# Attention masks from twelve bit rows a head, inverse row sums spread by a transfer, and a new order of four engines' programs, in a fused attention and mixture-of-experts kernel

## The chip, the cores and the metric

The kernel runs on one core of a Trainium2 chip. The metric is the device time of one execution in microseconds, lower is better. A core has TensorE (PE in the rows; PEld are its weight loads), VectorE (DVE), ScalarE (ACT), GpSimd (POOL) and SyncE (SP), which here only issues transfers (DMAs). Each engine works through its own program in order; they meet at semaphores.

## The reference

Three stages follow each other. Shapes: 2 batches, 8 heads, 768 tokens, 64 columns a head, so 16 heads or 8 pairs of heads.

```python
q_bits = (q @ proj > 0); k_bits = (k @ proj > 0)           # 6 bits a token
mask = q_bucket[:, :, :, None] == k_bucket[:, :, None, :]  # all 6 bits equal
scores = np.where(mask, scale * (q @ k.T), -1e9)
attn = np.exp(scores - max); attn = attn / (attn.sum(-1) + 1e-9)
x = (attn @ v) -> [1536, 512]
h = x @ w_in; y = (h * sigmoid(1.702 * h)) @ w_out         # 512 -> 2048 -> 512
out = top-2-of-8 experts: sum of weight * (relu(y @ w1[e]) @ w2[e])
```

## The kernel before

All matrix products run on float32 data that is split into a high part (rounded to the type fp32r) and a low part (the rest), so that one product is two or three passes.

**Attention.** The 16 heads are worked in pairs `p` = 0 to 7, both heads of a pair held on 64 partitions each. A *unit* `u` is 128 queries of one head against its 768 keys: 6 units a head, 12 a pair, 96 in all. Two units are a *step* `g`, 48 steps in all. A unit goes through: `scores(u)` on PE (4 matmuls of 384 columns into the PSUM tile SP, two SP tiles); `row_max(u)` on DVE; `exps(u)` on ACT, into ES, row sums into RS; `turn`, six 128x128 transposes of ES on PE into the PSUM tile PT (two PT tiles, each holding a *group* of four blocks, three groups a step); `p_high` on ACT rounds a group into PHI; `p_low` on DVE subtracts, into PLO; `values(g)`, 12 matmuls of 256 columns into the one PSUM tile O; `o_other` (ACT) and `o_add` (DVE) add the halves of O into XT.

**The operands of the scores.** A score is `QA.KA + QB.KB`. Rows 0 to 63 of QB and KB hold the high parts of q and k, the other 64 rows a one-hot encoding of the token's bucket (0 or 1 for q, 0 or -2^100 for k), which gives the mask. The queue of SP copies parts from tile to tile, since they lie on other partitions: `parts_a(p)` issues six copies for the first head of a pair, `masks_a(p)` two, `all_b(p)` eight for the second head. POOL splits q and k of the next pair (`split_qk`), which it may only start when all these copies of the present pair are done, since they read the tiles QHI, QLO, KHI, KLO.

**One-hot rows.** For each pair and each half of the tokens (384 columns): six matmuls give 24 rows of projections in the PSUM tile PR (`mask_bits`), DVE makes bits of them (BITS), two bf16 matmuls against a sign matrix SEL count the agreeing bits (`mask_q`, `mask_k`, line 1237), ACT and DVE make OHQ and OHK from the counts.

**Row sums.** DVE makes the inverse sums RIV (`reciprocals`, lines 907 and 909). For each pair PE spreads them over 64 partitions by 24 matmuls against the identity (`spread(p, 0)` and `spread(p, 1)`, line 1287), DVE multiplies XT by them in PSUM (`x_scaled`), ACT rounds into XH (`out_high`) and POOL subtracts into XL (`x_part`). XH and XL feed the next stage.

**Order.** The order on PE, ACT and DVE is written out by hand in `pe_step(g)`, `act_step(g)` and `dve_step(g)`; the queue of SP and the program of POOL are loops over the pairs. In each pair POOL also splits 1024 columns of the dense layer's weights, and SP loads q, k and v for the next pair.

**Dense layer and experts.** After the attention come three blocks of 512 tokens against w_in and w_out, the routing, and 31 tiles of 128 rows through the experts. None of these is touched except for the waits on the scaled x.

Of the kernel before, what the change touches and what calls it, by code (L numbers as in the profile page):

```python
# [28 lines left out]
def build(nc, qt, kt, vt, proj, w_in, w_out, gates, noise, w1, w2, out, yr, ys):  # L29
# [5 lines left out]
    NB = proj.shape[1]  # L35
# [27 lines left out]
    ROWS = 4 * NB  # L63
# [8 lines left out]
    with ctx:  # L72
# [34 lines left out]
        sb("pad10r", [P, 256], F32, room)  # L107
# [3 lines left out]
        PS = sb("PS", [P, 4, ROWS], F32R, room)  # L111
        PSF = sb("PSF", [P, 2, ROWS], F32, room)
        sb("pad11", [P, 256 - UNITS - 6 * ROWS], F32, room)
# [5 lines left out]
        SELT = sb("SELT", [P, 2, ROWS], F32, room)  # L119
        SEL = sb("SEL", [P, 2, P], BF16, room)  # L120
# [30 lines left out]
        KF = sb("KF", [P, S], F32, late)  # L151
        late.close()
        OHK = sb("OHK", [P, S], F32R, room)
        OHQ = sb("OHQ", [P, S], F32R, room)
        ES = [sb(f"ES{n}", [P, S], F32, room) for n in range(2)]
        VS.append(sb("VS1", [P, QT, P], F32R, room))
        BITS = sb("BITS", [P, S], BF16, room)
# [40 lines left out]
        PIX = sb("PIX", [P, NB], I32)  # L198
        SHF = sb("SHF", [P, NB], I32)
        BIT = [sb(f"BIT{n}", [P, NB], I32) for n in range(2)]  # L200
        BITF = sb("BITF", [P, NB], F32)
        SIGN = sb("SIGN", [P, NB], F32)
        POP = sb("POP", [P, 1], F32)
        NPOP = sb("NPOP", [P, 1], F32)
# [52 lines left out]
        psf_zeroed = sem("psf_zeroed")  # L257
        selt_zeroed = sem("selt_zeroed")
# [3 lines left out]
        selt_ready = sem("selt_ready")  # L262
        selt_turned = sem("selt_turned")
        pop_ready = sem("pop_ready")
        sel_ready = sem("sel_ready")
# [14 lines left out]
        ohq_psum = sem("ohq_psum")  # L280
        ohq_ready = sem("ohq_ready")
        ohk_psum = sem("ohk_psum")
        ohk_ready = sem("ohk_ready")
# [89 lines left out]

        def own(h):

            return slice(h % 2 * D, h % 2 * D + D)
# [35 lines left out]
        def _(sp):  # L412
# [4 lines left out]
            def load_k(p):  # L417
                at_least(sp, asm_a, 128 * p)
                at_least(sp, asm_b, 128 * p)
                sp.dma_start(KF[:, :], kt[p]).then_inc(k_loaded, 16)  # L420
# [21 lines left out]

            def masks_a(p):
                sp.wait_ge(ohq_ready, 2 * (p + 1))
                place(QB[0], C, OHQ, C, asm_a)
                sp.wait_ge(ohk_ready, 2 * (p + 1))
                place(KB[0], C, OHK, C, asm_a)

            def all_b(p):
                at_least(sp, s_ready, 2 * QT * p)  # L450
                place(QA[1], C, QHI, C, asm_b)
                place(QA[1], A, QLO, C, asm_b)
                place(KA[1], C, KLO, C, asm_b)
                place(KA[1], A, KHI, C, asm_b)
                place(QB[1], C, QHI, C, asm_b)
                place(KB[1], C, KHI, C, asm_b)
                place(QB[1], A, OHQ, A, asm_b)
                place(KB[1], A, OHK, A, asm_b)
# [14 lines left out]
            sp.wait_ge(psf_zeroed, 1)  # L473
            for which in range(2):
                for h in range(2):
                    col = (2 * which + h) * NB
                    sp.dma_start(PSF[own(h), which, col:col + NB], proj).then_inc(proj_loaded, 16)
# [14 lines left out]

            sp.wait_ge(asm_a, 128 * PAIRS)
# [39 lines left out]
        def _(pool):  # L533
            pool.memset(ident[:, :], 0.0).then_inc(zeroed, 1)
            pool.memset(PSF[:, :, :], 0.0).then_inc(psf_zeroed, 1)
            pool.memset(SELT[:, :, :], 0.0).then_inc(selt_zeroed, 1)
# [37 lines left out]

            def x_part(p, i):

                pool.wait_ge(x_high, 2 * p + i + 1)
# [17 lines left out]
            pool.iota(PIX[:, :], pattern=[[0, NB]], base=0, channel_multiplier=1).then_inc(iotas_ready, 1)  # L595
            pool.iota(SHF[:, :], pattern=[[1, NB]], base=0, channel_multiplier=0).then_inc(iotas_ready, 1)
            pool.wait_ge(nil_ready, 1)
            split_v(0)
            for p in range(PAIRS):
# [7 lines left out]
                if p:  # L607
                    for i in range(2):
                        x_part(p - 1, i)
# [44 lines left out]
            pool.wait_ge(x_ready, 2 * PAIRS)  # L654
# [53 lines left out]
        def _(act):  # L708
            def one_hot_q(m, bank):

                act.wait_ge(ohq_psum, m + 1)
                at_least(act, asm_a, 128 * (m // 2))
                at_least(act, asm_b, 128 * (m // 2))
                act.activation(OHQ[:, half_cols(m % 2)], bank[:, 0:HALF], ACT.Relu, bias=NPOP[:, :], scale=1.0)\
                   .then_inc(ohq_ready, 1)
# [21 lines left out]
            def out_high(p, i):  # L737

                act.wait_ge(x_ready, 2 * p + i + 1)
# [4 lines left out]
            act.wait_ge(pop_ready, 2)  # L744
            for m in range(2):
                one_hot_q(m, PT[m])
            def act_step(g):

                p, at = divmod(g - 2, 6)
                ahead = 0 <= p < PAIRS - 1  # L750
                if 0 <= g < STEPS_A:
                    p_high(3 * g + 1)
                if at == 5 and p >= 0:
                    out_high(p, 0)
                if at == 0 and ahead:
                    one_hot_q(2 * (p + 1), PR)
# [847 lines left out]
```

## Time and profile before

| | us |
|---|---|
| runs shown | 988.34, 989.92, 985.32; median 988.34 |
| the profiled execution's own time | 989.58 |
| its span, first to last instruction | 987.8 |
| start of the first scores | 21.9 |
| attention, from there to the dense layer's first full block | 21.9 to about 284 |
| a pair of heads in the steady part, one to the next | 31.4 to 31.7 |

Engine shares of the span: PE 93%, DVE 44%, ACT 36%, POOL 51%. In the attention alone DVE and ACT are much busier than these means. In the views, a row of PE has the start of an instruction or of a run of equal instructions, and then its duration. Matmuls are pipelined: the time that one takes from the engine is the distance to the start of the next, not its duration.

### The profile page before, as it was taken

What the parts mean: (1) busy time and instruction counts of PE and PEld (TensorE: products, weight loads), DVE (VectorE), ACT (ScalarE), POOL (GpSimd) and SP (SyncE); (2) the same over time, 40 slices, a digit from 0 to 9 for tenths busy, and PEclk for the clock granted to TensorE, in tenths of its full rate; (3) what the DMA queues carried; (4) which work ended last, traced back from release to release, by engine and by line L of the source; (5) the groups of instructions that cost most, each with busy time, mean ns of one, the idle gap of its engine ahead of it and who ended that gap; (6) DMA issues with size and microseconds to landing.
All of it is one profiled execution on the core that took longest, in us unless ns stands there. A gap on an engine that the chain in (4) does not pass through costs nothing.

```text
span 987.8 us, 14940 instructions
## 1 busy us (share of the span) xinstructions
PE 922.8 (93%) x5123; PEld 777.6 (79%) x5123; DVE 432.0 (44%) x717; ACT 350.8 (36%) x653; POOL 499.1 (51%) x255
## 2 busy tenths in 40 slices
PE   3999999999999999999999819999999999999995
PEld 1888888898978887778777717888888888888884
DVE  3889889999932232223222385222222222222221
ACT  1778777877832221112112301222222222222220
POOL 1563465545359000000009329887848488985654
PEclk8899999999999999999999959999999999999998
DMA  8555647565464001000113341380405045151693
GB/s 220 169 138 161 161 121 195 120 153 125 126 234 165 1 1 42 1 1 1 43 55 117 107 147 45 121 306 25 190 29 192 28 190 192 29 196 43 163 232 54
DMA packets 48307, 114.53 MB, mean 116 GB/s; under 512 B 6321, under 2 KB 6321, under 8 KB 48242
## 3 DMA queue, kind: packets, MB, share of 16 engines
q1 hardware_dynamic: 36018, 87.92, 29.3%
q0 software_dynamic: 6176, 14.43, 6.0%
q10 hardware_dynamic: 6048, 11.27, 3.0%
q8 instruction: 46, 0.75, 0.3%
q14 instruction: 19, 0.16, 0.0%
HBM read 65.89 MB, written 24.38 MB: 91 GB/s over the span
## 4 chain that ended last, share of the span: by engine, by line
PE 81%; DMA 5%; DVE 4%; POOL 3%; SPq 3%; issue 2%; ACT 2%; POOLq 0%; ACTq 0%; DVEq 0%
PE H L1519 6%; PE H L1520 6%; PE H L1521 6%; PE Y L1540 6%; PE Y L1542 6%; PE Y L1541 6%; PE HP L1370 5%; PE HP L1372 4%; PE HP L1371 4%; PE O L1274 4%; PE PT L1260 4%; PE YP L1390 4%; PE YP L1392 4%; PE YP L1391 4%; DMA KB<-OHK 3%; SPq L429 3%
## 5 line engine op out<-in xcount | busy, mean ns | idle before, releaser
L548 POOL TENSOR_TENSOR W<-RAW,NIL 128x2048 fp32r<-128x2048 f32 (+1 forms) x44 | 144.9, 3292 | 248.4 <-DMA RAW<-in_w_dram 248.3
L589 POOL TENSOR_TENSOR W<-RAW,W 128x2048 fp32r<-128x2048 f32 (+1 forms) x44 | 184.6, 4196 | 3.4
L985 DVE TENSOR_TENSOR HP<-HP,SG 128x512 f32<-128x512 f32 x48 | 33.6, 699 | 166.7 <-ACT SG L778 166.7
L1519 PE MATMUL H<-W,TXH 128*128 x248 | 100.3, 404 | 3.1 <-DVE TXL L1172 1.8
L1540 PE MATMUL Y<-W,THH 128*128 x248 | 99.4, 401 | 2.1 <-DVE THL L1178 2.1
L895 DVE TENSOR_TENSOR PLO<-PT,PHI 128x512 fp32r<-128x512 f32 x144 | 96.4, 684 | 6.6 <-ACT PHI L728 4.3
L845 ACT ACTIVATE THH<-TH 128x512 fp32r<-128x512 f32 x62 | 33.7, 596 | 181.3 <-DVE STG L1183 162.9
L1520 PE MATMUL H<-W,TXH 128*128 x248 | 97.5, 393 | 0.0
L1521 PE MATMUL H<-W,TXL 128*128 x248 | 97.4, 393 | 0.0
L1542 PE MATMUL Y<-W,THL 128*128 x248 | 96.9, 391 | 0.0
L890 DVE TENSOR_REDUCE NMX<-SP 128x1 f32<-128x768 f32 x96 | 90.4, 942 | 14.5 <-PE SP L1250 14.5
L1541 PE MATMUL Y<-W,THH 128*128 x248 | 96.5, 389 | 0.0
L1260 PE MATMUL PT<-ident,ES 128*128 128x128 f32 x576 | 92.9, 278 | 0.8 <-DVE PLO L895 0.6
L720 ACT ACTIVATE ES<-SP,NMX 128x768 f32<-128x768 f32 x96 | 86.3, 899 | 17.3 <-DVE NMX L890 10.4
L778 ACT ACTIVATE SG<-HP 128x512 f32<-128x512 f32 x48 | 28.7, 598 | 177.4 <-PE HP L1372 177.4
L728 ACT ACTIVATE PHI<-PT 128x512 fp32r<-128x512 f32 x144 | 85.6, 596 | 14.8 <-PE PT L1260 12.2
L1274 PE MATMUL O<-PHI,VS 128*128 128x256 f32 x288 | 82.9, 311 | 0.3 <-DVE XT L902 0.3
L1172 DVE TENSOR_TENSOR TXL<-TX,TXH 128x512 fp32r<-128x512 f32 x31 | 21.4, 691 | 134.5 <-ACT TXH L835 134.5
L1249 PE MATMUL SP<-KA,QA 128*128 128x384 f32 x192 | 70.6, 368 | 8.0 <-DMA KB<-OHK 7.2
L1370 PE MATMUL HP<-XH,W 128*128 128x512 f32 x192 | 76.3, 397 | 0.0
L1183 DVE TENSOR_SCALAR STG<-Y,WSL 128x512 f32 (+1 forms) x31 | 23.3, 750 | 120.9 <-PE Y L1542 120.9
L1390 PE MATMUL YP<-W,GH 128*128 128x512 f32 x192 | 74.9, 390 | 0.6 <-issue 0.6
(230 smaller groups left out, 1912.9 us busy)
## 6 DMA issues: line engine op xcount, KB each, us to landing
RAW<-in_w_dram SPq DMA_DIRECT2D x32, 1024.0 KB, 9.9
result_slots<-ZERO SPq DMA_DIRECT2D x1, 7936.0 KB
result_slots<-STG ACTq DMA_DIRECT2D x31, 256.0 KB, 2.4
RAW<-in_w_in_dram SPq DMA_DIRECT2D x4, 1024.0 KB, 5.8
RAW<-in_w_out_dram SPq DMA_DIRECT2D x4, 1024.0 KB, 6.4
QF<-in_qt_dram SPq DMA_DIRECT2D x8, 384.0 KB, 5.3
KF<-in_kt_dram SPq DMA_DIRECT2D x8, 384.0 KB, 3.1
VF<-in_vt_dram SPq DMA_DIRECT2D x8, 384.0 KB, 5.2
```

What stands on the lines that cost most here:

```text
L548: pool.tensor_tensor(out, src, nil.to_broadcast(shape), ALU.add).then_inc(done, 1)
L589: pool.tensor_tensor(W[:, bass.ds(part + WPART + off, size)], RAW[slot * 2 + which][:, bass.ds(off, size)], W[:, bass.ds(part + off, size) ...
L1260: last = pe.transpose(PT[n % 2][:, col:col + P], ES[u % 2][:, c * P:(c + 1) * P], ident[:, :])
L1274: last = pe.matmul(O[:, 0:SQ].rearrange("p (t n) -> p t n", t=2), VS[h % 2][:, c, :], parts[g % 2][:, :, c, :], start=(c == 0 and parts is ...
L1370: pe.matmul(hp, wh, xh, start=(d == 0), stop=False)
L1390: pe.matmul(YP[:, tt, :], gh, wh, start=(f == 0), stop=False)
L1519: pe.matmul(hp, TXH[:, d, :], wh, start=(d == 0), stop=False)
L1520: pe.matmul(hp, TXH[:, d, :], wl, start=False, stop=False)
L1521: last = pe.matmul(hp, TXL[:, d, :], wh, start=False, stop=(d == DC - 1))
L1540: pe.matmul(Y2[:, :], THH[:, c, :], wh, start=(c == 0), stop=False)
L1541: pe.matmul(Y2[:, :], THH[:, c, :], wl, start=False, stop=False)
L1542: last = pe.matmul(Y2[:, :], THL[:, c, :], wh, start=False, stop=(c == FC - 1))
```

## The change

**Masks.** The host lays the projection out as a 128x112 array. The six matmuls of `mask_bits` now give 56 rows: rows 0 to 23 for q, 32 to 55 for k, 12 for each head, each of the six bits twice. DVE makes `bit` of one copy and `bit - 1` of the other (the tile OTHER says which, and it is the other way round for k); ACT multiplies the rows of k by 2^100 (`key_bits`). In the product of the 12 rows a bit that differs gives -2^100, one that agrees 0. QB and KB are now used to 76 rows, and the copies of masks are 12 rows each, in place of 64. The one-hot matmuls, SEL, OHQ and OHK are gone, and the sign matrix with what makes it at the start. The projection is loaded in one transfer in place of four.

**Row sums.** For pairs 0 to 6, PE transposes the pair's 12 columns of RIV in one operation into PR (`turn_sums`), DVE copies these 12 rows to TURNED (`sums_out`), and SP stores them to DRAM, waits for that, and loads them back in two transfers that repeat the rows over 64 partitions each (`spread_sums`), into RSP, which has the room of KF. POOL multiplies XT by RSP and makes XH and XL (`x_pair`). The last pair keeps the old way. `load_k` waits for the multiplication two pairs back; the first block of the dense layer waits for `pair_low`.

**Order.** `pe_step`, `act_step` and `dve_step` are written anew.

```diff
-    ROWS = 4 * NB
+    ROWS = proj.shape[1] // 2
+    K_ROWS = 32
+    BITS_OF = (ROWS - K_ROWS) // 2
+    SHARED = D + BITS_OF
...
+            def spread_sums(p):
+                sp.wait_ge(sums_turned, p + 1)
+                sp.dma_start(sums[p], TURNED[0:2 * QT, :]).then_inc(sums_stored, 16)
+                sp.wait_ge(sums_stored, 16 * (p + 1))
+                for n, rows in enumerate((A, C)):
+                    sp.dma_start(RSP[rows, :].rearrange("p (a b) -> p a b", b=P),
+                                 sums[p:p + 1, n * QT:(n + 1) * QT, :].to_broadcast([D, QT, P])).then_inc(sums_loaded, 16)
...
             for p in range(PAIRS):
                 parts_a(p)
+                if p >= 2:
+                    spread_sums(p - 2)
                 if p:
                     load_v(p)
...
+            def x_pair(p):
+                pool.wait_ge(sums_loaded, 32 * (p + 1))
+                pool.wait_ge(o_sum, 2 * NG * (p + 1))
+                pool.tensor_tensor(whole(XT, p), whole(XT, p), RSP[:, :], ALU.mult).then_inc(pair_scaled, 1)
+                pool.wait_ge(pair_scaled, p + 1)
+                high(whole(XH, p), whole(XT, p), [S], pair_high)
+                pool.wait_ge(pair_high, p + 1)
+                pool.tensor_tensor(whole(XL, p), whole(XT, p), whole(XH, p).bitcast(F32), ALU.subtract)\
+                    .then_inc(pair_low, 1)
...
                 if p:
-                    for i in range(2):
-                        x_part(p - 1, i)
+                    x_pair(p - 1)
...
+            def key_bits(m):
+                act.wait_ge(bits_ready, m + 1)
+                rows = BITS[K_ROWS:ROWS, half_cols(m % 2)]
+                act.activation(rows, rows, ACT.Copy, scale=FAR).then_inc(keys_ready, 1)
...
-                dve.tensor_scalar(BITS[0:ROWS, half_cols(m % 2)], bank[0:ROWS, 0:HALF], 0.0, None, ALU.is_gt)\
-                   .then_inc(bits_ready, 1)
+                dve.tensor_scalar(BITS[0:ROWS, half_cols(m % 2)], bank[0:ROWS, 0:HALF], 0.0, OTHER[0:ROWS, :],
+                                  ALU.is_gt, ALU.subtract).then_inc(bits_ready, 1)
...
+            def turn_sums(p):
+                pe.wait_ge(rinv_ready, 2 * p + 2)
+                pr_turn(sums_turned, p + 1)
+                pe.transpose(PR[0:2 * QT, 0:P], RIV[:, 2 * p * QT:2 * (p + 1) * QT], ident[:, :]).then_inc(sums_psum, 1)
...
+                if 0 <= g - 1 < STEPS_A:
+                    turn(2 * g - 1, 3 * g - 2, 0, 2, 2, None)
...
+                if 0 <= 2 * g + 1 < UNITS:
+                    scores(2 * g + 1)
+                if 0 <= g - 2 < STEPS_A - 1:
+                    values(g - 2, 3, QT)
+                if 0 <= g - 1 < STEPS_A:
+                    turn(2 * g - 1, 3 * g - 1, 2, QT, 0, 3 * g - 2)
+                if 0 <= g < STEPS_A:
+                    turn(2 * g, 3 * g, 0, 4, 0, 3 * g - 1)
+                if 0 <= 2 * g + 2 < UNITS:
+                    scores(2 * g + 2)
+                if 0 <= g - 1 < STEPS_A - 1:
+                    values(g - 1, 0, 2)
+                if 0 <= g < STEPS_A:
+                    turn(2 * g, 3 * g + 1, 4, QT, 0, 3 * g)
+                if 0 <= g - 1 < STEPS_A - 1:
+                    values(g - 1, 2, 3)
```

How the rows move. On PE, before, near a step in which PE also spreads the sums (L1260 are transposes, L1287 the spreading, L1249 and L1250 scores, L1274 values, L1237 a one-hot matmul):

```order
L1260 MATMUL PT0<-ident,ES0 128x128 x4
L1287 MATMUL PR<-ident,RIV 64x128 x8
L1260 MATMUL PT1<-ident,ES0 128x128 x2
L1249 MATMUL SP1<-KA0,QA0 128x384
L1250 MATMUL SP1<-KB0,QB0 128x384
L1249 MATMUL SP1<-KA0,QA0 128x384
L1250 MATMUL SP1<-KB0,QB0 128x384
L1260 MATMUL PT1<-ident,ES1 128x128 x2
L1274 MATMUL O<-PHI1,VS1 128x256
```

In the changed program the same engine has, at the step in which it turns the sums (L1255 transposes, L1294 the sums, L1244 and L1245 scores, L1269 values):

```order
L1255 MATMUL PT1<-ident,ES1 128x128 x2
L1294 MATMUL PR<-ident,RIV 12x128
L1244 MATMUL SP1<-KA0,QA0 128x384
L1245 MATMUL SP1<-KB0,QB0 128x384
L1244 MATMUL SP1<-KA0,QA0 128x384
L1245 MATMUL SP1<-KB0,QB0 128x384
L1269 MATMUL O<-PHI1,VS1 128x256
```

Behind the values that follow stand the four last blocks of that odd unit and the four first of the next even one:

```order
L1269 MATMUL O<-PLO1,VS1 128x256
L1255 MATMUL PT0<-ident,ES1 128x128 x4
L1255 MATMUL PT1<-ident,ES0 128x128 x4
L1244 MATMUL SP0<-KA0,QA0 128x384
L1245 MATMUL SP0<-KB0,QB0 128x384
```

One short transpose stands where matmuls of the spreading stood; the first two blocks of an odd unit (ES1) are transposed before the scores and its other four after them, next to the first four of the following even unit; the last two of that unit come later still, between values.

On the queue of SP, before, one pair from the last copy of `parts_a` on (L429 are copies from tile to tile, L424 and L415 loads of v and q):

```order
L429 DMA KB<-KHI 64x768
L424 DMA VF<-in_vt_dram 128x768 [waits v_low]
L415 DMA QF<-in_qt_dram 128x768 [waits q_low]
L429 DMA QB<-OHQ 64x768 [waits ohq_ready]
L429 DMA KB<-OHK 64x768 [waits ohk_ready]
L429 DMA QA<-QHI 64x768 [waits s_ready]
```

The same queue in the changed program:

```order
L430 DMA KB<-KHI 64x768
L471 DMA inverse_sums<-TURNED 12x128 [waits sums_turned]
L474 DMA RSP<-inverse_sums 64x768 [waits sums_stored]
L474 DMA RSP<-inverse_sums 64x768
L425 DMA VF<-in_vt_dram 128x768 [waits v_low]
L415 DMA QF<-in_qt_dram 128x768 [waits q_low]
L430 DMA QB<-BITS 12x768 [waits bits_ready]
L430 DMA KB<-BITS 12x768 [waits keys_ready]
L430 DMA QA<-QHI 64x768 [waits s_ready]
```

Three transfers, and a wait for the first of them to land, now stand between `parts_a` and the loads of v and q, ahead of the masks.

## Rows read from the trace of the kernel before

**Rows 1.** Busy time by stretch: one pair, and one step without extra work.

```profile
162.00:193.50 31.50, 31.06 (x232) 27.51 (x232) 28.97 (x47) 25.01 (x53) 17.17 (x14) 1.00 0.57 139
177.30:181.52 4.22, 4.22 (x33) 4.13 (x32) 4.10 (x7) 3.81 (x9) 1.60 (x2) 1.00 0.68 149
```

(Columns: stretch, its length, then busy time and instructions of PE, PEld, DVE, ACT and POOL, granted clock, share of the DMA engines, GB/s.)

**Rows 2.** Timeline of PE: a one-hot matmul between transposes, and both spreadings.

```profile
164.07 0.60 PE L1260 MATMUL PT<-ident,ES 128*128 128x128 f32 x4
164.61 0.33 PE L1237 MATMUL PR<-BITS,SEL 24*128 24x384 bf16 x1
164.87 0.44 PE L1260 MATMUL PT<-ident,ES 128*128 128x128 f32 x2
...
166.15 0.66 PE L1287 MATMUL PR<-ident,RIV 128*64 128x128 f32 x8
166.74 0.39 PE L1274 MATMUL O<-PHI,VS 128*128 128x256 f32 x1
...
184.38 0.60 PE L1260 MATMUL PT<-ident,ES 128*128 128x128 f32 x4
...
185.94 0.44 PE L1260 MATMUL PT<-ident,ES 128*128 128x128 f32 x2
```

**Rows 3.** Waits up to 345 us: total, times, longest.

```profile
PE PR L1231 <- POOL KLO L563: 4.4, 6, 1.6
```

**Rows 4.** Timeline of PE in a step without extra work.

```profile
206.75 0.28 PE L1274 MATMUL O<-PHI,VS 128*128 128x256 f32 x1
...
207.46 0.82 PE L1260 MATMUL PT<-ident,ES 128*128 128x128 f32 x6
208.04 0.42 PE L1249 MATMUL SP<-KA,QA 128*128 128x384 f32 x1
...
210.27 0.34 PE L1249 MATMUL SP<-KA,QA 128*128 128x384 f32 x1
...
210.97 0.28 PE L1274 MATMUL O<-PHI,VS 128*128 128x256 f32 x1
```

**Rows 5.** The page's groups of PLO and PHI: busy, mean ns, idle before.

```profile
L895 DVE TENSOR_TENSOR PLO<-PT,PHI 128x512 fp32r<-128x512 f32 x144 | 96.4, 684 | 6.6 <-ACT PHI L728 4.3
L728 ACT ACTIVATE PHI<-PT 128x512 fp32r<-128x512 f32 x144 | 85.6, 596 | 14.8 <-PE PT L1260 12.2
```

**Rows 6.** Timeline of the queue of SP, with two starts of `all_b` (177.49, 209.02).

```profile
177.49 0.46 SPq L429 DMA_DIRECT2D QA<-QHI  x1
...
193.77 0.46 SPq L429 DMA_DIRECT2D QA<-QHI  x1
...
198.97 0.94 SPq L415 DMA_DIRECT2D QF<-in_qt_dram  x1
204.19 0.47 SPq L429 DMA_DIRECT2D QB<-OHQ  x1
...
209.02 0.46 SPq L429 DMA_DIRECT2D QA<-QHI  x1
```

**Rows 7.** DMA issues: times issued, KB each, median us to landing.

```profile
KB<-KHI SPq DMA_DIRECT2D x16, 192.0 KB, 4.1
...
PSF<-in_proj_dram SPq DMA_DIRECT2D x4, 1.5 KB, 2.7
```

**Rows 8.** Waits up to 345 us: POOL's wait for the copies.

```profile
POOL QHI L548 <- DMA KB<-OHK: 56.2, 7, 8.5
```

**Rows 9.** Timeline of POOL: first and last split of q and k.

```profile
186.98 1.47 POOL L548 TENSOR_TENSOR QHI<-QF,NIL 128x768 fp32r<-128x768 f32 x1 [8.08 <-DMA KB<-OHK]
...
191.87 1.83 POOL L563 TENSOR_TENSOR KLO<-KF,KHI 128x768 fp32r<-128x768 f32 x1
```

**Rows 10.** The small DVE operation at line 907: duration in ns, least, median, most.

```profile
L907 DVE TENSOR_SCALAR RIV<-RS x16: 159/422/1611, 39.5 to 272.9; 128x6 f32<-128x6 f32 x16
```

**Rows 11.** Timeline at the start: the last mask transfer, the first scores.

```profile
15.83 0.60 SPq L429 DMA_DIRECT2D KB<-OHK  x1
...
21.94 0.69 PE L1249 MATMUL SP<-KA,QA 128*128 128x384 f32 x1 [7.24 <-DMA KB<-OHK]
```

More of the change, by code:

```diff
@@ L150, in build @@
         late = ExitStack()
-        KF = sb("KF", [P, S], F32, late)
+        RSP = sb("RSP", [P, S], F32, late)
         late.close()
-        OHK = sb("OHK", [P, S], F32R, room)
-        OHQ = sb("OHQ", [P, S], F32R, room)
+        KF = sb("KF", [P, S], F32, room)
         ES = [sb(f"ES{n}", [P, S], F32, room) for n in range(2)]
         VS.append(sb("VS1", [P, QT, P], F32R, room))
-        BITS = sb("BITS", [P, S], BF16, room)
+        BITS = sb("BITS", [P, S], F32, room)
         TBF = sb("TBF", [P, SQ], F32, room)
@@ L197, in build @@
         ident = sb("ident", [P, P], F32)
[L198 to L204, printed above, removed]
+        PIX = sb("PIX", [P, 1], I32)
+        ODD = [sb(f"ODD{n}", [P, 1], I32) for n in range(3)]
+        OTHER = sb("OTHER", [P, 1], F32)
         LT = sb("LT", [P, P], BF16)
@@ L472, in _ @@
             load_k(0)
[L473 to L477, printed above, removed]
+            sp.dma_start(PSF[:, :, :].rearrange("p w r -> p (w r)"), proj).then_inc(proj_loaded, 16)
             load_v(0)
@@ L980, in _ @@
-            for g in range(STEPS_A + 2):
+                if 0 <= 2 * g + 5 < UNITS:
+                    row_max(2 * g + 5)
+                if 0 <= g < STEPS_A - 1:
+                    o_add(g)
+                if 0 <= g + 1 < STEPS_A:
+                    p_low(3 * g + 5)
+                if 0 <= g - 1 < 3 * HEADS and (g - 1) % 3 == 0:
+                    reciprocals((g - 1) // 3)
+                p, at = divmod(g - 6, 6)
+                if at == 0 and 0 <= p < PAIRS - 1:
+                    sums_out(p)
@@ L981, in _ @@
+            for g in range(-3, STEPS_A + 7):
                 dve_step(g)
@@ L1013, in _ @@
             gated(0, 0)
+            dve.wait_ge(pair_scaled, PAIRS - 1)
             gate_low(0, 0)
@@ L1232, in bits @@
                 last.then_inc(bits_psum, 1)
-            def one_hot(p, n, which, bank):
-                pe.wait_ge(bits_ready, 2 * p + n + 1)
-                pe.matmul(bank[:, 0:HALF], SEL[0:ROWS, which, :], BITS[0:ROWS, half_cols(n)], start=True, stop=True)\
-                  .then_inc(ohk_psum if which else ohq_psum, 1)
             def scores(u):
@@ L1336, in pe_step @@
-                if 2 * g + 5 < UNITS:
-                    scores(2 * g + 5)
-                if 0 <= g + 1 < STEPS_A:
-                    turn(2 * g + 3, 3 * g + 4, 0, 2, 2, None)
             pe.wait_ge(ident_ready, 1)
-            pe.wait_ge(selt_ready, 4)
-            for which in range(2):
-                last = pe.transpose(O[0:ROWS, which * P:(which + 1) * P], SELT[:, which, :], ident[:, :])
-            last.then_inc(selt_turned, 1)
             pe.wait_ge(proj_ready, 1)
```

257 lines of the change are left out of this document (101 added, 156 removed).

## The prediction, made before the changed kernel ran

> **What bounds the kernel now.** I read the page first (PE busy for 93% of the span), then the busy time by stretch, because the change touches only the attention. In one pair of heads PE is busy for 31.06 of 31.50 us, and in a step without extra work for all of 4.22 us, with DVE at 4.10 and ACT at 3.81 [rows 1]. So PE's throughput sets the time of the attention, and DVE and ACT follow 3% and 10% behind it. Next the timeline of PE, for what one pair consists of: six steps of 4.22 us are 25.3, and the other 6.2 us are extra work that lies between them. From the list of waits: PE has one wait that comes back in every pair, for the low part of k from POOL (KLO), 4.4 us in all [rows 3]. From the queue of SP and the timeline of POOL, how that wait comes about: the copies of `all_b` start when the pair before is scored, at 177.49 [rows 6]; they land some 9.4 us later, POOL has waited for them (56.2 us in seven pairs [rows 8]) and then needs 186.98 to 193.70 for its four splits [rows 9], and PE starts the projections at once. Behind the attention the dense layer and the experts are bound by PE too, and nothing of them changes.
>
> **The parts, one by one.** The sum is made against the profiled execution's own time, 989.58 us (span 987.8); the median of the runs shown is 988.34, 1.24 lower.
>
> *One-hot matmuls gone.* Between two runs of transposes one costs PE 164.07 to 164.87, which is 0.80 us, where the four transposes alone take about 0.38 (six take 0.58 to the start of the next work [rows 4]). So 0.42 us each [rows 2], of which 0.26 is the matmul and the rest a pause ahead of it. Four for each pair, seven pairs inside the steady part: 28 x 0.42 = 11.8 us off. DVE and ACT lose their two operations for each pair too.
>
> *Spreading gone for seven pairs.* The short one takes 166.15 to 166.74, 0.59 us; the long one 184.38 to 185.94 less the four transposes, 1.56 - 0.38 = 1.18 [rows 2]. 7 x 1.77 = 12.4 us off.
>
> *Turning the sums.* One transpose for each pair behind two others. Bounds: 0.1 us like one of the six of 0.58 [rows 4], 0.42 like a one-hot with its pause [rows 2]. It is nearest to a transpose among transposes; I take 0.2, so 1.4 us on.
>
> *Projections.* Six matmuls with 56 rows for 24, over the same 384 columns. PE's time goes with columns here: nothing. The second score matmul over 76 rows for 128: the same 384 columns, nothing. I found no row that speaks for a gain, nor for a loss.
>
> *The wait for KLO.* The last two of the eight copies of `all_b` shrink from 64 rows to 12. Eight copies need 9.4 us, so two of them up to 2 us; at the chain's end I take 1.5 us. That is more than the 4.4 / 6 = 0.7 us for each pair that PE waits [rows 3], and in the new order as many units of scores, seven, stand between the start of the copies and the projections as before. 4.4 us off; at worst none, if the small copies land no earlier.
>
> *The start.* Before the first scores at 21.94 us, KB<-OHK was issued at 15.83 [rows 11]. What goes: the one-hot chain of DVE, PE and ACT (about 1.5 us ahead of that issue), three loads of the projection on SP, and some 0.3 MB of 4 MB that the transfers ahead of it carry. Between 1 and 4.4 us; I take 3 off.
>
> *DVE, ACT, POOL.* Each pair DVE gives up two OHK operations and two multiplications of x (about 2.3 us of 28.97) and gains a 12-row copy (0.2 us); ACT gives up about 2.2 us of 25.01 and gains two operations on 24 rows, about 0.5 us each. With PE at 6 x 4.22 + 2.1 for two projections + 0.2 = 27.7 us a pair, both stay under it: DVE 26.9, ACT 23.8. POOL goes from 17.2 to about 20.4 us (three passes over 768 columns, as in rows 9 at 1.5 to 1.8 us each, for 2.1 us before). What hides POOL's new work is its idle time ahead of the splits, 8.1 us a pair [rows 8, 9]. If that cover were gone, each microsecond would come back as a wait for KLO.
>
> *The new order.* PE's step has the same 8 score matmuls, 12 transposes and 12 value matmuls, and as many changes between transposes and others, so 4.22 us. The room in it I laid out from the rows: scores 0.70, six values 0.71, six transposes 0.58 [rows 4]. From the step's start: two transposes to 0.19, scores 0.89, six values 1.6, four transposes 2.0 (the odd unit is now complete in PT), four 2.4, scores 3.1, four values 3.6, then two transposes that need the odd unit's group subtracted. The group: last transpose's tail 0.25 (0.82 against 0.58 [rows 4]) to 2.25, ACT's PHI 0.60 to 2.85, DVE's PLO 0.68 to 3.53 [rows 5], and two hand-overs of some 0.05: 3.6. The slack is about nothing. In the ordinary step it closes; where DVE is late it doesn't.
>
> *New waits.* (a) DVE's small operation at line 907 takes 159 ns at best but 1611 at most [rows 10], and in the timeline the long ones are those beside a busy POOL. It comes twice a pair, right behind that PLO, and POOL is busier now. I take 0.3 us for each pair. (b) The queue of SP: from the first copy of `parts_a` at 193.77 the loads of v and q are issued until 199.9, and there were 4.3 us idle until the first mask copy at 204.19 [rows 6]. Into them go: the store (it lands 2.7 us after issue when alone, like 1.5 KB of projection, 4.1 when behind other copies, like KB<-KHI [rows 7]), and two loads of some 0.6 to 0.9 us issue each: 4.4 to 5.9 us. The idle time is filled, and the pair is 3.8 us shorter. The mask copies go out about 12.5 us after `parts_a` starts and land 2.5 to 4.1 later, 15 to 16.6; PE wants them at about 14.3 (two steps, the two projections, and 3.7 us more). That is 0.7 to 2.3 us late, but a late pair gives the next one's chain as much room, so half of it stays: 0.35 to 1.15, I take 0.7. Together 1.0 us for each pair, 7 us on; from nothing to 14.
>
> Here the Trainium skill speaks against the change: "DMA: Bandwidth & Descriptors", section "Anatomy of one DMA", says that a transfer costs about 2 us however small, most of it the confirmation from the memory written, and most for DRAM. The small transfers here show 2.7. By the page's figure the sum would be 0.7 us for each pair better at most; I go by the rows. On (a), "SBUF — State Buffer", section "Who interferes with whom", says that VectorE in certain modes and GpSimd exclude each other for a whole instruction; the 159 to 1611 ns agree with that.
>
> The sum: 989.58 - 11.8 - 12.4 + 1.4 - 4.4 - 3 + 7 = 966.4 profiled, and 1.24 less against the median: 965.
>
> **The rivals.** *No new waits.* The same sum without the 7: 958. For it speaks that no engine is over its time; against it the slack of nothing above. *The new transfers bound the pair.* The two RSP loads of 192 KB each queue with v and q; if they land as late as the loads ahead suggest, POOL starts `x_pair` late, then splits q and k late, and PE waits for KLO again; POOL's slack there is under 2 us. Some 1.5 us for each pair more than forecast: 975, up to 983. *Slower: the order has too little room.* The place is the step: PLO of the odd unit's group, with nothing to spare, and `exps` ahead of the same transposes. If ACT or DVE comes x late in every step, that is 47 x. The change pays back until x = 31 / 47 = 0.66 us; at 0.9 it gives 958 + 42 = 1000. For it: DVE at 4.10 and ACT at 3.81 of 4.22 already [rows 1], in order, so each hold-up is passed on. Against: laid out as above, DVE closes its round in 4.1. *It doesn't do what it says*, PE still bound by something common: then DVE's 4.1 would have to be 4.8 a step; within 0.5% of before, about 988.
>
> **How the numbers follow.** Forecast (959 to 971) 0.52; no new waits (under 959) 0.13; bound by transfers (971 to 983) 0.20; no change 0.06; slower 0.09. A measurement of this kernel tells apart about 0.5%, 4.9 us: under 983.4 counts as faster. Faster 0.85, same 0.06, slower 0.09. The range 955 to 981 leaves out the slower case, no change, and the tails.
>
> **What would show it.** In the profile after: a pair takes about 28.7 us and not 31.5; no matmul on BITS; a run of transposes one longer where the sums are turned; PE's wait for KLO gone or under 1 us in all; the first scores near 19 us; a wait of PE for KB<-BITS of under 1.2 us at the first scores of a pair; PE idle behind some of DVE's line 907; POOL at 20 us a pair. The prediction is wrong if a step without extra work takes over 4.4 us, or if `x_pair` waits for its sums so long that the splits start late.

## The result, and the profile after

The changed kernel takes 969.62 us (median of five runs, 967.42 to 976.65) where the kernel before took 987.78 beside it: the ratio is 0.9833, 95% interval 0.9808 to 0.9858, so 1.7% faster. Five more runs on another chip gave 971.35 (967.32 to 975.6) against 987.59, ratio 0.9829 [0.9802, 0.9856]. The forecast was 965, the range 955 to 981.

The profiled execution is the slowest of the first five, 976.65 us (span 974.9). It is read first, since it shows the loss at its largest; a second trace (968.13 us, span 966.4) follows.

The waits up to 330 us, changed kernel, first trace (total, times, longest). Scores are lines 1244 and 1245 now:

```profile
POOL XT L594 <- DMA RSP<-inverse_sums: 52.1, 7, 10.2
POOL QHI L563 <- DMA KB<-BITS: 27.7, 7, 10.2
...
PE SP L1244 <- DMA KB<-BITS: 16.1, 4, 5.9
```

PE's wait for KLO [rows 3] is gone. In its place PE waits four times for the last mask copy; one of the four is the start (5.88 us, where before had 7.24 [rows 11]), the other three are 10.2 us together. POOL's wait for the copies has halved (27.7 us for 56.2 [rows 8]), and its idle time has moved ahead of `x_pair`.

Timeline of PE in the same trace, the first scores of pairs (start, duration, idle before):

```profile
19.90 0.69 PE L1244 MATMUL SP<-KA,QA 128*128 128x384 f32 x1 [5.88 <-DMA KB<-BITS]
...
80.65 0.69 PE L1244 MATMUL SP<-KA,QA 128*128 128x384 f32 x1 [3.59 <-DMA KB<-BITS]
...
141.92 0.45 PE L1244 MATMUL SP<-KA,QA 128*128 128x384 f32 x1 [1.95 <-DMA KB<-BITS]
...
203.49 0.69 PE L1244 MATMUL SP<-KA,QA 128*128 128x384 f32 x1 [4.69 <-DMA KB<-BITS]
```

Every second pair stalls. The first score matmul lasts 0.69 us behind the two long stalls and 0.45 behind the short one. Busy time by stretch says why (columns as in [rows 1]; the ninth is the granted clock):

```profile
80.60:84.00 3.40, 3.35 (x13) 3.35 (x14) 1.55 (x2) 0.00 (x0) 1.86 (x3) 0.50 0.60 137
84.00:88.00 4.00, 4.00 (x25) 4.00 (x24) 2.27 (x4) 2.72 (x6) 3.32 (x3) 0.73 0.52 180
...
141.92:145.00 3.08, 3.08 (x22) 3.08 (x23) 1.83 (x3) 0.91 (x2) 3.00 (x3) 1.00 0.99 216
...
169.14:197.24 28.10, 27.99 (x207) 26.71 (x206) 26.32 (x44) 24.00 (x51) 18.03 (x14) 1.00 0.58 134
```

Behind the stall of 3.59 us TensorE was granted 0.50 of full speed, 1.2 GHz, for at least 3.4 us and 0.73 in the mean of the next 4. With PE busy throughout, as in these rows, I estimate that this costs 3.4 x 0.50 + 4 x 0.27 = 2.8 us on top of the stall; behind the stall of 4.69 it is as much (0.50 for four, then 0.75 for four). Behind that of 1.95 the clock stayed at 1.00. The last row is a pair that did not stall: 28.10 us for the 31.50 of before [rows 1], PE busy for 27.99 of it.

Why the masks are late is in the queue of SP, here ahead of the stall that ends at 203.49 in the same trace (start of the issue, time on the queue):

```profile
184.25 0.52 SPq L430 DMA_DIRECT2D QA<-QHI  x1
...
188.56 0.94 SPq L471 DMA_DIRECT2D inverse_sums<-TURNED  x1
191.87 1.11 SPq L474 DMA_DIRECT2D RSP<-inverse_sums  x2
193.03 0.59 SPq L425 DMA_DIRECT2D VF<-in_vt_dram  x1
193.66 0.42 SPq L415 DMA_DIRECT2D QF<-in_qt_dram  x1
194.13 0.80 SPq L430 DMA_DIRECT2D QB<-BITS  x1
194.97 0.79 SPq L430 DMA_DIRECT2D KB<-BITS  x1
```

And in the chain that ended last, whose pieces are start, duration and what, the copies that the three stalls wait for:

```profile
73.52 7.08 DMA KB<-BITS
...
136.29 5.58 DMA KB<-BITS
...
194.97 8.48 DMA KB<-BITS
```

The last mask copy goes out 10.7 us after the first copy of `parts_a`; that is earlier than the 12.5 of the forecast. But in this trace it takes 5.6 to 8.5 us to land, where I had 2.5 to 4.1. Ahead of them on the same queue stand, issued within 3.1 us, two loads of RSP, v and q: 2 x 192 KB and 2 x 384 KB, 1.18 MB, and the transfers moved 217 GB/s around the first stall. The Trainium skill, "DMA: Bandwidth & Descriptors", section "Queues, rings and completion order", says that each DMA engine takes the descriptors of one queue in the order in which they were put there. The 8.48 us of a 36 KB copy agree with that.

The second trace of the same kernel, from the repeat. PE waits for the same copies, shorter:

```profile
19.86 0.69 PE L1244 MATMUL SP<-KA,QA 128*128 128x384 f32 x1 [6.39 <-DMA KB<-BITS]
...
77.50 0.44 PE L1244 MATMUL SP<-KA,QA 128*128 128x384 f32 x1 [0.89 <-DMA KB<-BITS]
135.01 0.44 PE L1244 MATMUL SP<-KA,QA 128*128 128x384 f32 x1 [1.34 <-DMA KB<-BITS]
193.92 0.44 PE L1244 MATMUL SP<-KA,QA 128*128 128x384 f32 x1 [1.48 <-DMA KB<-BITS]
```

Here the three stalls are 3.7 us together and the clock stays at 1.00 behind each. The same 1.18 MB stand ahead of the last mask copy, but it lands after 3.75, 5.01 and 5.26 us. Why it took up to 3 us longer in the first trace stays open. From the first scores to the dense layer this trace takes 242.0 us and the first one 253.5. Of the 11.5 between them, 6.5 are stalls and some 5.5 the two stretches at a lower clock. So these stalls can move one execution of this kernel by 11 us against another, and its ten executions lie between 967 and 977 us. The kernel with the masks first, below, spreads over 3.6; other variants spread over 5 to 8 with stalls of under 2 us or none in their traces, so the spread alone proves nothing.

### The profile page after: what moved, and what is told of

Same layout as the page of the kernel before. It is cut to its first block, busy times and chain, and to the rows that moved or that the text cites. A ratio compares the mean times of both kernels' runs of the same rounds, so it can differ in the third digit from the quotient of the medians.

```text
span 974.9 us, 14460 instructions
## 1 busy us (share of the span) xinstructions
PE 904.9 (93%) x4928; PEld 776.6 (80%) x4928; DVE 411.0 (42%) x687; ACT 344.7 (35%) x639; POOL 520.8 (53%) x259
## 3 DMA queue, kind: packets, MB, share of 16 engines
q1 hardware_dynamic: 35338, 85.66, 28.7%
## 4 chain that ended last, share of the span: by engine, by line
PE 79%; DMA 5%; DVE 5%; SPq 4%; POOL 2%; ACT 2%; issue 1%; POOLq 0%; ACTq 0%; DVEq 0%
PE H L1496 6%; PE H L1498 6%; PE Y L1517 6%; PE H L1497 6%; PE Y L1519 6%; PE Y L1518 6%; PE HP L1346 5%; PE HP L1348 4%; PE HP L1347 4%; PE O L1269 4%; PE PT L1255 4%; PE YP L1366 4%; PE YP L1367 4%; PE YP L1368 4%; SPq L430 4%; DMA KB<-BITS 4%
## 5 line engine op out<-in xcount | busy, mean ns | idle before, releaser
L900 DVE TENSOR_TENSOR PLO<-PT,PHI 128x512 fp32r<-128x512 f32 x144 | 98.2, 686 | 10.6 <-ACT PHI L749 8.2
L1255 PE MATMUL PT<-ident,ES 128*128 128x128 f32 x576 | 90.3, 279 | 2.1 <-ACT ES L741 0.8
L791 ACT ACTIVATE SG<-HP 128x512 f32<-128x512 f32 x48 | 28.7, 598 | 177.1 <-PE HP L1348 177.1
L1244 PE MATMUL SP<-KA,QA 128*128 128x384 f32 x192 | 75.2, 392 | 16.1 <-DMA KB<-BITS 16.1
L1269 PE MATMUL O<-PHI,VS 128*128 128x256 f32 x288 | 80.9, 303 | 0.4 <-DVE XT L907 0.4
L1269 PE MATMUL O<-PLO,VS 128*128 128x256 f32 x288 | 76.1, 285 | 0.0
```

What stands on the lines that cost most here:

```text
L1255: last = pe.transpose(PT[n % 2][:, col:col + P], ES[u % 2][:, c * P:(c + 1) * P], ident[:, :])
L1269: last = pe.matmul(O[:, 0:SQ].rearrange("p (t n) -> p t n", t=2), VS[h % 2][:, c, :], parts[g % 2][:, :, c, :], start=(c == 0 and parts is ...
```

## The experiments

Each median is of four to six executions. The first four kernels ran on one chip, the next four on a second, the last two on a third; the kernel before took 988.22, 987.59 and 988.3 us there. "Attention" is the time in the trace from the first scores to the dense layer's first full block: 262.0 us before, 253.5 and 242.0 in the two traces of the change.

The stage behind the attention has a spread of its own, which no edit touches. In six traces it takes 701.3 to 701.7 us, in four 704.0 to 705.3. In all of them TensorE is granted 0.50 there while the tokens are routed to the experts; over the 50 us from 275 us behind the dense layer's first full block the mean is 0.69 in those six and 0.66 in those four, the half clock lasting some 3 us longer. (The kernel before has 703.8 and the one with its sums spread by PE 704.0, both at 0.69.) So a single profiled execution compares the attentions best by the time at which the dense layer's first full block starts, and this sets it beside the medians:

| kernel | dense layer starts | behind it | median |
|---|---|---|---|
| before | 284.0 | 703.8 | 987.78 |
| the change, first and second trace | 273.4, 261.8 | 701.5, 704.6 | 969.62, 971.35 |
| masks ahead of the loads | 254.7 | 705.3 | 961.74 |
| store early | 257.3 | 701.7 | 962.91 |
| sums spread by PE, new order | 267.3 | 704.0 | 973.45 |
| masks alone | 267.0 | 701.7 | 973.94 |
| q alone behind the masks | 255.1 | 701.6 | 961.74 |
| both mends | 253.0 | 704.0 | 959.49 |
| old order, masks first | 265.3 | 701.4 | 968.5 |
| the same, inverse sums later | 259.1 | 704.4 | 965.35 |
| masks first for the first pair alone | 260.6 | 701.3 | 964.03 |

**Masks ahead of the loads.** In the loop of SP over the pairs:

```diff
                 if p >= 2:
                     spread_sums(p - 2)
+                masks_a(p)
                 if p:
                     load_v(p)
                 if p + 1 < PAIRS:
                     load_q(p + 1)
-                masks_a(p)
```

> The changed kernel with one edit on SP's queue: the loads of v and q of a pair are issued behind the two mask copies in place of ahead of them. Theory A (the masks' copies land late because the two loads of the sums and the loads of v and q, 1.1 MB, stand ahead of them in the same transfers): PE's wait for KB<-BITS at the starts of pairs, 10.2 us in the profile of the changed kernel, falls under 3 us, the stretches at half clock behind it go, and the time falls to 952 to 960 us. Theory B (the queue of SP is held up by its wait for the store of the sums to land, 2.4 us a pair, whatever stands behind it): the wait stays near 10 us, the time stays at 965 to 972. Theory C (the new order is too tight, and the waits for masks are only where its lag shows): a step without extra work stays at 4.30 us or more and the time moves by less than 3 us.

Measured: 961.74 us (960.76 to 964.32), ratio 0.9741 [0.9721, 0.976], some 8 us under the change; attention 236.8. The waits up to 330 us:

```profile
POOL XT L594 <- DMA RSP<-inverse_sums: 44.0, 7, 7.5
POOL QHI L563 <- DMA KB<-BITS: 14.5, 7, 4.4
...
PE SP L1244 <- DMA KB<-BITS: 4.8, 1, 4.8
```

One wait of PE for masks is left, that of the start, and it ends at 17.82 us. The store and SP's wait behind it are as they were. So the loads of v and q ahead of the masks are the cause of the stalls. The 1.7 us by which the time missed theory A's band are not a wait of PE in this attention; the stage behind it took 705.3 us here, the most of all traces. Busy time of one pair, and of one step without extra work:

```profile
135.00:163.00 28.00, 27.87 (x207) 26.59 (x206) 26.25 (x44) 23.94 (x51) 18.70 (x13) 1.00 0.66 177
...
145.00:149.30 4.30, 4.30 (x34) 3.96 (x33) 3.84 (x8) 2.86 (x8) 4.14 (x4) 1.00 0.85 186
```

PE is the bound, as the prediction had it, at 28.1 us in most pairs.

**The store of the sums issued ahead of the copies**, the loads as in the change:

```diff
             for p in range(PAIRS):
+                if p >= 2:
+                    store_sums(p - 2)
                 parts_a(p)
                 if p >= 2:
                     spread_sums(p - 2)
```

`store_sums` has the first two lines of `spread_sums`, the wait for TURNED and the store; the wait for the store and the two loads stay where they were.

> The changed kernel with the store of the sums issued ahead of the six copies of parts_a, and only the loads behind them, so that SP hardly waits for the store. Theory A (bytes ahead of the masks): the loads of sums, v and q start 2 to 3 us earlier and so do the masks; the wait for KB<-BITS falls from 10 us to about half, time 960 to 967. Theory B (the wait for the store): the wait for KB<-BITS goes under 2 us, time 952 to 960. Theory C: under 3 us of change.

Measured: 962.91 us (959.35 to 965.27), ratio 0.9745 [0.9722, 0.9768]; attention 238.0. Stalls on the masks of 0.28, 0.33, 0.68 and 1.28 us remain. The time is in theory A's band, and the four stalls together, 2.6 us, are fewer than its "about half" of 10.2: the wait for the store matters in so far as all the loads, and the masks behind them, go out some 3 us earlier without it. SP's waits for the store fall from 15.0 us in the changed kernel's first trace to 1.0. The clock stays at 1.00 in this attention.

**Sums spread by PE, new order; and the masks alone.** The first takes out `turn_sums`, `sums_out`, `spread_sums` and `x_pair`, and puts `spread`, `x_scaled`, `out_high` and `x_part` for all pairs into the new order. The second also puts the three steps back as they were, without the one-hot work:

```diff
-                p, at = divmod(g - 7, 6)
-                if at == 0 and 0 <= p < PAIRS - 1:
-                    turn_sums(p)
+                for i in range(2):
+                    p, at = divmod(g - 7 - i, 6)
+                    if at == 0 and 0 <= p < PAIRS - 1:
+                        spread(p, i)
```

> The changed kernel (twelve bit rows, new order of PE, ACT and DVE) with the inverse sums spread by PE, as before the change, for all pairs: no store, no loads of sums, no multiplication on GpSimd. Theories A and B both: no wait for KB<-BITS, no stretch at half clock; PE gets back 1.8 us a pair, 12 us; time 962 to 968, the transfers of the sums having cost about what the spreading by PE costs. Theory C: small waits in every step remain and the time is over 972.

> The kernel before with the twelve bit rows alone: one-hot matmuls gone, row sums and order as before. By the terms of the sum: 11.8 us for the one-hot matmuls, 2 for the start, and 0 to 4 for the wait for KLO off: 970 to 975 us. If the new order is what gives the gain (theory D), this one stays within 5 us of before; if the order costs (theory C), this one is as fast as the changed kernel or faster.

Measured: 973.45 us (972.13 to 974.19), ratio 0.9853 [0.9835, 0.9871], and 973.94 (970.83 to 976.09), 0.9861 [0.9839, 0.9883]. Bit rows alone thus bring 14.3 us of 988.2, which was expected. The new order adds nothing measurable while PE spreads the sums, and 973.45 is outside the 962 to 968 expected of it. It is in theory C's range, but not by its mechanism: PE's waits in this trace between 25 and 262 us are 0.6 in all. The pair is 29.86 us in the one and 29.76 in the other. Against the new order with the masks first, 961.74, the transfer of the sums is worth 11.7 us, near the 12.4 - 1.4 = 11.0 of the forecast. In these 11.7 is also what the masks' place gains at the start, since this kernel still has the load of q ahead of them: its first scores come at 19.16, against 17.82. As the change was made, the transfer keeps 4 of the 11.7.

**The change again, q alone behind the masks, both mends, and the old order.** Four kernels on one chip.

> The changed kernel once more, as the yardstick on the chip of its neighbours, and with a second trace of its stalls. Theory A (each mask copy lands late because 1.16 MB of loads stand ahead of it in SP's queue; PE then stalls at the first scores of every second pair, and after a long stall runs at half clock for some microseconds): 967 to 972, and in the trace two or three stalls of 1.5 to 5 us on KB<-BITS behind the start, each one of over 3 us followed by rows of a granted clock near 0.5. Rival F (the stall happened by chance in one slow profiled run, and the usual run has none): stalls under 1 us each, and then the 8 us between this kernel and the one with the masks ahead of the loads would need another cause.

Measured: 971.35 us, as above. Three stalls, but of 0.89 to 1.48 us, and no fall of the clock: the mechanism of theory A with a smaller dose than the first trace showed.

```diff
                 if p:
                     load_v(p)
+                masks_a(p)
                 if p + 1 < PAIRS:
                     load_q(p + 1)
-                masks_a(p)
```

> A smaller dose of theory A: only the load of q goes behind the two mask copies; the two loads of the spread sums and the one of v stay ahead, 0.79 MB in place of 1.18. At the 217 GB/s that the transfers moved around the stall of the changed kernel, 0.39 MB is 1.8 us. Theory A: the copies land some 1.8 us earlier, a stall of 2 to 5 us becomes 0.2 to 3, few or no half-clock stretches follow, time 962 to 967, between the kernel with all the loads behind (961.7) and the changed one (969.6). Rival G (it is the load of v alone, or the store and its wait, that the masks can't stand behind; q is harmless): no change, 968 to 971. Rival H (q's own load is all of it): 960 to 962.

Measured: 961.74 us (958.41 to 964.36), ratio 0.9732 [0.971, 0.9755]; attention 237.7. By the time it is rival H's, "q alone is all of it". The trace has one stall behind the start, of 0.71 us. With stalls of 0.9 to 1.5 us, as in the second trace, 1.8 us less of queue is enough to end nearly all of them. My band for theory A was made from the 2 to 5 us of the first trace and came out 0.3 too high. Rival G is out. Between theory A, by which only the bytes count, and rival H this kernel can't decide, and none was run with v's load alone moved. For the first pair, which has no load of v there, it is the same program as the one with both loads behind.

> Both mends together: mask copies ahead of the loads of v and q, and the store of the sums issued ahead of the copies of parts_a, so that the two loads of the spread sums don't wait for it. If the late masks are all that the queue costs (theory A), the two mends cure the same thing and don't add: 960 to 963, as the first alone (961.7). If the wait for the store costs something of its own (theory B), they add: 955 to 959.

Measured: 959.49 us (958.69 to 960.49), ratio 0.9712 [0.9697, 0.9727], between the two bands: the store's wait costs 0 to 3 us of its own. It has the lowest median of all, 2.9% under before. But its interval overlaps that of each mend by itself, so that the two add is not shown.

The old order with the sums by a transfer and the masks first keeps the three steps of before, and takes `turn_sums` and `sums_out` where `spread(p - 1, 1)` and `x_scaled(p - 1, 1)` stood (cut from `pe_step`, against the old order):

```diff
                 if at == 1 and p >= 1:
-                    spread(p - 1, 1)
+                    turn_sums(p - 1)
```

> Bit rows and sums by a transfer, mask copies ahead of the loads of v and q, but PE, DVE and ACT in the order of the kernel before: the new order's part, in the best version so far (961.7). With the sums spread by PE the order was worth nothing (973.45 new, 973.94 old). Theory D (the order is neutral here too): 959 to 964. Theory E (the old order has the shorter step, 4.22 us for 4.30, and that holds): 47 x 0.08 = 3.8 off, 956 to 959. Theory K (the new order was needed for the transfer, since in the old one the turning and its pause cut into a step without room, or the sums come a step later and POOL's splits with them): 965 to 975, with a wait of PE for KLO or for the turned sums.

Measured: 968.5 us (968.45 to 968.89), ratio 0.9803 [0.979, 0.9817]; attention 247.7, 29.70 us a pair, in theory K's range. Here the new order is worth 6.8 us by the medians, which are from two chips (6.1 by the ratios). Its dense layer starts 10.6 us later, at 265.3 for 254.7. Waits of PE between 25 and 262 us in this kernel:

```profile
PE PT L1254 <- DVE PLO L903: 4.0, 8, 0.7
PE PR L1231 <- POOL KLO L578: 2.0, 4, 1.3
PE O L1268 <- DVE XT L910: 2.0, 7, 0.3
```

What holds DVE up is one small operation, on 6 columns. Timelines of DVE and of POOL at one place:

```profile
183.87 2.04 DVE L915 TENSOR_SCALAR RIV<-RS 128x6 f32<-128x6 f32 x1
185.94 0.19 DVE L917 RECIPROCAL RIV<-RIV 128x6 f32<-128x6 f32 x1
```

```profile
181.52 1.90 POOL L563 TENSOR_TENSOR W<-RAW,NIL 128x1024 fp32r<-128x1024 f32 x1
183.49 2.38 POOL L615 TENSOR_TENSOR W<-RAW,W 128x1024 fp32r<-128x1024 f32 x1
```

It ends at 185.91, and POOL's split of a weight piece at 185.87; the reciprocal of the same size behind it takes 0.19. It is the operation of [rows 10]. This is not one place alone: of the sixteen in this trace six take 0.15 or 0.16 us, and the ten others, 0.36 to 2.21 us long, each end 0.02 to 0.04 us behind the end of an instruction of POOL. The Trainium skill, "SBUF — State Buffer", section "Who interferes with whom", says that a `tensor_scalar` can take the ports that DVE shares with GpSimd, and then one of the two waits for the other's whole instruction. These rows agree.

**The same, with the inverse sums one step later**, where POOL is idle in that trace:

```diff
-                if g >= 3 and g % 3 == 0 and g // 3 <= HEADS:
+                if g >= 4 and g % 3 == 1 and g // 3 <= HEADS:
                     reciprocals(g // 3 - 1)
```

> The kernel with the old order, sums by a transfer and the masks first (968.5), with one thing moved: DVE takes the inverse row sums one step later. In its trace the small operation on the row sums takes 1236 ns in the mean (353 in the new order), and at 183.87 us it lasts 2.04 us, to 185.91, where GpSimd's split of a weight piece ends at 185.87; PE waits behind it for DVE. One step later GpSimd is idle in that trace. Theory L (what the new order is worth here is only that this small operation no longer falls beside GpSimd): about 0.9 us less for each of some twelve to fourteen such operations, part of which PE sees; its mean falls to under 450 ns and the time to 960 to 964. Theory M (the order of PE's own work matters: the transposes and value groups come in a better succession): 967 to 970, though the operation is short now. In between, 964 to 967, both have a part.

Measured: 965.35 us (962.49 to 966.27), ratio 0.9762 [0.9743, 0.9782]; the mean of the operation falls from 1021 to 391 ns over the sixteen, and PE's wait for PLO to 1.7 us in all. The time lies in between theories L and M. Of the 6.8 us some 3.2 are thus a matter of where this operation falls. (By the ratios, as the two ran on different chips, it is 4.1.) In the traces the dense layer starts 6.2 us earlier, at 259.1, of the 10.6. By either count about half is this operation. Of the rest, PE's waits for KLO, 2.5 us in this trace, and for PLO, 1.7, are what the new order hardly has; that they are the rest is not shown, as nothing was run that takes them away alone.

**The masks first for the first pair alone.**

```diff
+                if p == 0:
+                    masks_a(p)
                 if p:
                     load_v(p)
                 if p + 1 < PAIRS:
                     load_q(p + 1)
-                masks_a(p)
+                if p:
+                    masks_a(p)
```

> The changed kernel, with the mask copies ahead of the load of q for the first pair alone; from the second pair on they stand behind the loads as in the change. The first scores came at 19.90 and 19.86 us in the changed kernel's two traces, and at 17.82, 17.35, 16.67 and 17.53 in the four with the masks first. Theory A with both its places: first scores near 17.4, so 2 to 2.5 us off, 967 to 969 beside 969.6 and 971.35, and the stalls of the later pairs stay as they were; the other 6 of the 8 us are the pairs'. Rival N (the late start is what makes the later pairs late, since their chain begins with it): the stalls go as well, 962 to 964. Rival O (the start takes nothing off the end, something else being late): no change, 970 to 971.

Measured: 964.03 us (961.67 to 969.2), ratio 0.9769 [0.9743, 0.9795]. The first scores come at 17.73 us, 2.1 earlier, as expected. The later stalls stay, 4.3 us in four, against 3.7 in three; so rival N falls by its trace. They come in four pairs one after the other, 0.41 to 1.79 us long. Busy time ahead of and behind the longest:

```profile
74.00:76.10 2.10, 0.32 (x3) 0.08 (x1) 1.35 (x3) 1.92 (x4) 2.02 (x2) 1.00 0.96 209
76.11:76.60 0.49, 0.49 (x3) 0.49 (x4) 0.00 (x0) 0.00 (x0) 0.49 (x1) 1.00 1.09 245
76.60:80.00 3.40, 3.40 (x16) 3.40 (x15) 1.55 (x2) 0.52 (x2) 2.65 (x4) 0.51 0.91 199
```

Here the granted clock falls to 0.50 behind a stall of 1.79 us, half a microsecond after PE has resumed, and is back at 0.95 from 80.0 on; it stayed at 1.00 behind the stall of 1.95 above. By these rows that costs an estimated 3.4 x 0.49 = 1.7 us.

The dense layer starts at 260.6 us, 1.2 earlier than in the second trace of the change and 6.0 later than with the masks first for all pairs. By the traces, then, both places count, and the pairs' is the larger, as theory A has it. The medians don't show that: this one is 5.6 to 7.3 us lower than the change's two, taken on other chips, where 2 to 2.5 were expected, and only 2.3 above the one with the masks first. Of the 4.5 us between this profiled execution and the second of the change, 3.3 lie behind the attention (701.3 for 704.6). What the rest of the difference between the medians is stays open, and with it how the 8 us divide between the start and the later pairs.

## Why the forecast held, and which of its steps failed

- **One-hot matmuls, the start's chain, the wait for KLO** (11.8, 3 and 4.4 us off, 19.2 together). The masks alone brought 14.3. In that kernel the first scores came at 18.38 us, 3.6 earlier, with the load of q still ahead of the masks. The three were not measured apart; their sum was 5 too large by the medians. By the traces the dense layer starts 17.0 us earlier (284.0 and 267.0): 3.6 of that is the start, 4.4 the wait for KLO, of which this trace has nothing, and some 9 are left for the one-hot matmuls. So the one-hot term was the one too large: some 0.32 us each in place of 0.42, as if the pause ahead of each went only in part. The change itself has its first scores only 2.0 us earlier, for the 3 of the sum.
- **Spreading by PE** (12.4 off, 1.4 on for the turning): 11.7 us between two kernels of which one also has the masks ahead of the loads, which made its start 1.3 earlier. So some 10.4 to 11.7 for 11.0: right within what these runs tell apart.
- **The step without extra work**: 4.30 us for the 4.22 of the forecast, PE busy throughout. Under the 4.4 that I named as its end. DVE 26.3 and ACT 24.0 a pair (26.9 and 23.8 forecast), POOL 18 to 18.7 (20.4 forecast).
- **The pair**: 28.1 without a stall, for 27.7; six times the 0.08 of the step is all of that. With the stalls the mean from the first pair's first scores to the last pair's is 29.0 in the second trace and 30.5 in the first, for "about 28.7".
- **Projections at no gain or loss**: nothing in the traces speaks against it; not measured alone.
- **The start**: first scores at 19.9 for "near 19". It could have been 17.4: the load of q for the next pair stands ahead of the first masks too, which I had overlooked.
- **New wait (a)**, behind DVE's small operation: 1.2 us in two waits of the second trace, 0.5 in the first, where I had 0.3 for each of seven pairs, 2.1. The mechanism was right. It is the old order with the transfer that shows its size.
- **New wait (b), the masks late: the step that failed.** The sum gave 0.7 us for each pair, 4.9 us, from masks issued at 12.5 and landing 2.5 to 4.1 later, 15 to 16.6 after `parts_a`. Measured: the last one issued at 10.7, landing 5.6 to 8.5 later in the first trace and 3.8 to 5.3 in the second. I took the landing time from rows where the copies went out behind other copies [rows 7], and not what 1.18 MB of loads in the same queue do to it, although the issue of just these loads is in the same sum. In the first trace the stalled pairs' masks are there 16.4 to 19.2 us after `parts_a`, and the stalls are 10.2 us. In the second they are there after 15.3 to 16.0, within the forecast's bounds, but only because an issue put too late and a landing put too early cancel: that part was luck. The stalls are 3.7 us there. My sign for this step, waits of under 1.2 us, failed in both traces, at up to 4.69 and 1.48. In the first trace some 5.6 us are lost to the lower clock behind two stalls, a term that the sum did not have at all. That a late pair gives the next one room would fit the alternation in the change's two traces, but it is not shown: with the masks first for the first pair alone, four pairs in a row stall, and a load of weights, too, goes out in every second pair only.
- **The total**: 965 forecast, 969.6 and 971.4 measured, the second just outside the band of 959 to 971. For a profiled execution the sum said 966.4, and these took 976.65 and 968.13. In the second of them waits (a) and (b) are 4.9 us for the 7 of the sum, so that what it lost there came from other terms: the one-hot matmuls, the start and 47 steps at 0.08 us more. These would make more than the 1.7 that it missed by, and what gave the difference back is open. With both loads behind the masks the kernel takes 961.7; the forecast's own 958 without new waits was 4 too low.
- **The rivals.** "The transfers bound the pair" named the right queue and the wrong victim. `x_pair` waits 52.1 us for its sums, but this cost PE nothing that the trace shows, as no wait for KLO came back. The second median lies at this rival's lower edge all the same, by the masks and not by POOL. "The order has too little room" did not happen. The new order's room was not even needed for the time while PE spread the sums.

## What to carry to other kernels

A small copy that an engine needs soon belongs ahead of prefetches in its queue: moving two copies past two loads of 384 KB was worth 8 to 10 us of 970 here. When costing a transfer, add the bytes issued shortly before it on the same queue, and when costing a stall, add what TensorE's clock may lose behind it: 1.7 to 2.8 us in the three cases here, and not by the stall's length alone. When one stage of a kernel varies by itself, as the one behind the attention does by 3 us here, compare the times up to where it starts beside the medians. A reordering may be worth nothing by itself (973.45 and 973.94) and 6.8 us together with another edit, so test it in both company and isolation.

## What the hardware showed beyond this

- Stalls of PE of 3.59 and 4.69 us were followed by a granted clock of 0.50 and then about 0.74, at an estimated 2.8 us each. A stall of 1.79 us was followed by 0.50 as well, from half a microsecond after its end and for 3.3 us; stalls of 0.89, 1.34, 1.48 and 1.95 us were not.
- A copy of 36 KB behind 1.18 MB of loads in its queue took from 3.75 to 8.48 us from issue to landing in the two traces of one kernel. The store of the sums, 6 KB, took 3.25 to 3.31 us where it stands in the chain of these two kernels and of the one with the first pair's masks first, and 4.87 once.
- A DVE operation on 6 columns, 153 ns at best, took 2210 ns at worst in the old order with the sums by transfer, until GpSimd's instruction ended; the reciprocal of the same size took 191 ns in the mean in every trace of a variant.
